# A gated scan ahead of two mixtures of experts: the bound taken into the scan's input, tanh and squares over both halves, the last chunk in two parts

**Trace summary.** How to read it: one execution, slowest core, us unless ns; L and a number is a source line. 1 busy time by engine, 2 the same in 40 slices (tenths; PEclk the granted TensorE clock), 3 DMA queues, 4 the chain that set the end, 5 groups by cost and what they waited for, 6 DMA issues and landing times. The chain is left out here.

```text
span 1373.0 us, 28229 instructions
## 1 busy us (share of the span) xinstructions
PE 1255.2 (91%) x9350; PEld 1174.3 (86%) x9351; DVE 809.7 (59%) x2131; ACT 742.4 (54%) x1363; POOL 391.1 (28%) x541
## 2 busy tenths in 40 slices
PE   4776679968999999999999997799999999999997
PEld 4676657844999999999999995799999999999996
DVE  6889877777566566656666665344345435335332
ACT  7988636552667676767667663343344434334332
POOL 0111100002444344434444443122222222222222
PEclk9989866568999999999999999899999999999999
DMA  7888523202122222213222213513133223111111
GB/s 233 272 276 264 169 89 91 71 24 76 56 78 70 71 77 78 79 63 107 77 77 71 75 43 92 168 39 108 46 103 104 77 74 104 46 42 41 41 43 46
DMA packets 81198, 129.12 MB, mean 94 GB/s; under 512 B 7974, under 2 KB 63919, under 8 KB 81104
## 3 DMA queue, kind: packets, MB, share of 16 engines
q1 hardware_dynamic: 61360, 73.04, 16.7%
q0 software_dynamic: 18656, 53.81, 12.5%
q10 hardware_dynamic: 1088, 1.06, 0.4%
HBM read 94.61 MB, written 35.10 MB: 94 GB/s over the span
## 5 line engine op out<-in xcount | busy, mean ns | idle before, releaser
L977 PE MATMUL ps<-xTh,w1h 128*128 128x256 f32 x1312 | 375.6, 286 | 5.0 <-issue 3.5
L981 PE MATMUL ps<-xTl,w1h 128*128 128x256 f32 x1312 | 372.2, 284 | 0.2 <-DVE xTl L1521 0.2
L978 PE MATMUL ps<-xTh,w1l 128*128 128x256 f32 x1312 | 372.1, 284 | 0.0
L1590 DVE SCALAR_TENSOR_TENSOR hidl<-ps,hidh 128x512 fp32r<-128x512 f32 x328 | 226.0, 691 | 227.2 <-ACT hidh L700 217.9
L700 ACT ACTIVATE hidh<-ps 128x512 fp32r<-128x512 f32 x328 | 195.8, 597 | 247.5 <-PE ps L981 237.8
L977 PEld LDWEIGHTS ps<-xTh,w1h 128*128 128x128 f32 x1312 | 251.8, 192 | 6.1 <-issue 3.9
L978 PEld LDWEIGHTS ps<-xTh,w1l 128*128 128x128 f32 x1312 | 252.0, 192 | 1.7
L981 PEld LDWEIGHTS ps<-xTl,w1h 128*128 128x128 f32 x1312 | 252.2, 192 | 0.6 <-DVE xTl L1521 0.4
L1014 PE MATMUL ps<-w2hl,hidh 128*128 128x512 f32 x672 | 239.0, 399 | 0.0
L998 PE MATMUL ps<-w2hl,hidh 128*128 128x264 f32 x640 | 185.1, 289 | 0.0
L1000 PE MATMUL ps<-w2hl,hidl 128*128 128x264 f32 x640 | 182.1, 284 | 0.0
(11 more groups left out here) (281 smaller groups left out, 2068.8 us busy)
## 6 DMA issues: line engine op xcount, KB each, us to landing
w1st<-in_moe_w_dram SPq DMA_DIRECT2D x20, 1024.0 KB, 5.6
w2room<-in_moe_w_dram SPq DMA_DIRECT2D x19, 1024.0 KB, 5.7
xrow<-y_rows POOLq DMA_DIRECT2D x44, 258.0 KB
arena<-in_r_gate_dram SPq DMA_DIRECT2D x19, 512.0 KB, 4.8
arena<-in_i_gate_dram SPq DMA_DIRECT2D x19, 512.0 KB, 5.9
arena<-in_x_dram SPq DMA_DIRECT2D x19, 512.0 KB, 6.3
h_rows<-w2room POOLq DMA_DIRECT2D x18, 512.0 KB, 4.2
out_dram<-yout,oi POOLq DMA_INDIRECT x86
```

Source lines behind the costliest of these rows:

```text
L977: pe.matmul(o, wh, xTh[:, hf, :], start=(hf == 0), stop=False)
L978: pe.matmul(o, wl, xTh[:, hf, :], start=False, stop=False)
L981: mm = pe.matmul(o, wh, xTl[:, hf, :], start=False, stop=(hf == HB - 1))
L1590: dve.scalar_tensor_tensor(out=hidl[:, 2 * fp:2 * fp + 2, :].rearrange("p c t -> p (c t)"), in0=bank(fp), scalar=0.0, in1=hidh[:, 2 * fp:2 ...
```

**Starting point.**

| | before |
|---|---|
| median of 3 runs | 1374.93 us (1373.61 to 1378.09) |
| span of the profiled execution | 1373.0 us |
| PE busy over the span | 1255.2 us (91%) |
| VectorE busy over the span | 809.7 us (59%) |
| ScalarE busy over the span | 742.4 us (54%) |
| HBM traffic over the span | 94 GB/s |

**Task.**

```python
a_t = np.exp(8.0 * sig_r * log_a_base)            # sig_r, sig_i: sigmoids of r_gate, i_gate
norm = np.sqrt(np.maximum(1.0 - a_t * a_t, 1e-06))
x_gated = norm * sig_i * x
for t in range(S):
    h = a_t[:, t] * h + x_gated[:, t]
    y[:, t] = h
# first mixture: one expert per token by logits y @ w_gate, taken in order of size,
# at most N // E tokens per expert:  relu(x @ w1[e]) @ w2[e]
# second mixture: expert by cosine similarity with expert_emb, output scaled by its softmax weight
```

**Patch.** The bound is no longer an instruction of its own: ScalarE takes the root of 0.25 - 0.25 a*a directly, and a maximum with 0.0005 is the first operation of the multiply that makes the scan's input. Both tanh and the square are one instruction over both halves, the decay is made in place of r's tanh, and the banks of PSUM are ordered by array. r, i and x have a semaphore each for their loads, and TensorE turns an array of both halves before the next array. The small constant loads move from SyncE's queue to ScalarE's. The root of the last chunk, its scan's input, its scan and its products and copies run in two parts, with five groups of products in place of six. The diff, cut to its core:

```diff
@@ -20,6 +20,7 @@
 BLOCK = 256
 SUB = BLOCK // P
 GATE_C = 8.0
+LEAST_NORM = 0.5e-3
 BIG = 3.0e38
 PAST = 2.0 ** 20
 CLOSED = 30000.0
@@ -282,11 +283,11 @@
         consts_dma, tri_made, iota_made = sem("consts_dma"), sem("tri_made"), sem("iota_made")
         const_step, act_step, emb_T = sem("const_step"), sem("act_step"), sem("emb_T")
         consts_ready = sem("consts_ready")
-        rows_loaded = [sem("rows_loaded0"), sem("rows_loaded1")]
+        r_loaded, i_loaded, x_loaded = ([sem(f"{n}{j}") for j in range(2)]
+                                        for n in ("r_loaded", "i_loaded", "x_loaded"))
         r_T, i_T, x_T = sem("r_T"), sem("i_T"), sem("x_T")
         r_free, i_free, x_free = sem("r_free"), sem("i_free"), sem("x_free")
-        decay_done, square_done, q_done, n_done = (sem("decay_done"), sem("square_done"), sem("q_done"),
-                                                   sem("n_done"))
+        decay_done, square_done, n_done = sem("decay_done"), sem("square_done"), sem("n_done")
         input_done, scan_done, mask_done = sem("input_done"), sem("scan_done"), sem("mask_done")
         row_T, row_copied, logits_made = sem("row_T"), sem("row_copied"), sem("logits_made")
         rows_stored = [sem("rows_stored0"), sem("rows_stored1")]
@@ -368,6 +369,11 @@
         GROUPS = len(row_groups(CHUNK))
         assert all(len(row_groups(t)) == GROUPS for t in tiles_of)
 
+        LAST_TILES = tiles_of[-1]
+        LAST_GROUPS = [((0, 0), (0, 1), (0, 2)), ((1, 0), (1, 1), (1, 2)), ((0, 3), (0, 4), (0, 5)),
+                       ((1, 3), (1, 4), (1, 5)), ((0, 6), (1, 6))]
+        assert LAST_TILES == 7 and LOAD == 4
+
         def units_before(s):
 
             return s * (CHUNK // LOAD * HB)
@@ -400,22 +406,15 @@
 
         @block.sync
         def _(sp):
-            sp.dma_start(ap_sb[:, 0, :], a_param.rearrange("(h p) -> p h", p=P),
-                         allow_slow_non_contiguous=True).then_inc(consts_dma, 16)
-            sp.dma_start(turn_gate[:, :, P:P + E], moe_w_gate.rearrange("(h p) e -> p h e", p=P)
-                         ).then_inc(consts_dma, 16)
-            sp.dma_start(emb[:, :], moe2_expert_emb).then_inc(consts_dma, 16)
-            sp.dma_start(tau[:, 0:1], moe2_tau.partition_broadcast(P)).then_inc(consts_dma, 16)
-
             def load_rows(s, par, tiles):
                 for j, n in loads(tiles):
                     if not (isinstance(s, int) and s == 0):
 
                         sp.wait_ge(x_T, units_before(s) - 2 * HB + HB * (j + 1))
-                    for k, a in enumerate((r_f, i_f, x_f)):
+                    for k, (a, loaded) in enumerate(((r_f, r_loaded), (i_f, i_loaded), (x_f, x_loaded))):
                         sp.dma_start(rows_in[:, j, k, 0:n, :],
                                      a[ds(s * CW + j * LW, n * P), :].rearrange("(t p) d -> p t d", p=P)
-                                     ).then_inc(rows_loaded[j], 16)
+                                     ).then_inc(loaded[j], 16)
 
             def load_folds():
                 for i, e in enumerate(fold_expert):
@@ -479,7 +478,10 @@
 
             def store_rows(s, tiles):
                 for hf in range(HB):
-                    pool.wait_ge(row_copied, GROUPS * s + GROUPS // HB * (hf + 1) + 2)
+                    if isinstance(s, int) and s == NS - 1:
+                        pool.wait_ge(row_copied, GROUPS * s + len(LAST_GROUPS) + 2)
+                    else:
+                        pool.wait_ge(row_copied, GROUPS * s + GROUPS // HB * (hf + 1) + 2)
                     pool.dma_start(h_rows[ds(s * CW, tiles * P), hf * P:(hf + 1) * P].rearrange(
                         "(t p) c -> p t c", p=P), rowbuf[:, 0:tiles, hf, 0:P]).then_inc(rows_stored[hf], 16)
 
@@ -612,34 +620,40 @@
             act.activation(ap_sb[:, 3, :], ap_sb[:, 2, :], ACT.Ln).then_inc(act_step, 1)
             act.wait_ge(const_step, 2)
 
+            banks = ps.rearrange("p (b c) -> p b c", c=512)
+
             def half(s, par, j, n):
                 c0, w = j * LW, n * P
-                u = lambda hf: units_before(s) + j * HB + hf
-
+                u = units_before(s) + j * HB
+                decay = a_sb[:, par, :, c0:c0 + w]
+
+                act.wait_ge(r_T, u + HB)
+                act.activation(decay, banks[:, 0:2, 0:w], ACT.Tanh, scale=0.5).then_inc(r_free, HB)
+                act.wait_ge(i_T, u + HB)
+                act.wait_ge(x_free, u + HB)
+                act.activation(th_i[:, :, 0:w], banks[:, 2:4, 0:w], ACT.Tanh, scale=0.5).then_inc(i_free, HB)
+                act.wait_ge(r_free, u + 2 * HB)
                 for hf in range(HB):
-                    act.wait_ge(r_T, u(hf) + 1)
-                    act.activation(th_r[hf][:, 0:w], bank(3 * hf)[:, 0:w], ACT.Tanh, scale=0.5).then_inc(r_free, 1)
-                    act.wait_ge(i_T, u(hf) + 1)
-                    act.wait_ge(x_free, u(hf) + 1)
-                    act.activation(th_i[:, hf, 0:w], bank(3 * hf + 1)[:, 0:w], ACT.Tanh, scale=0.5
-                                   ).then_inc(i_free, 1)
-                    act.wait_ge(r_free, u(hf) + 3)
-                    act.activation(a_sb[:, par, hf, c0:c0 + w], th_r[hf][:, 0:w], ACT.Exp,
+                    act.activation(decay[:, hf, :], decay[:, hf, :], ACT.Exp,
                                    bias=ap_sb[:, 4, hf:hf + 1], scale=ap_sb[:, 4, hf:hf + 1]).then_inc(decay_done, 1)
-                for hf in range(HB):
-                    act.wait_ge(decay_done, u(hf) + 1)
-                    act.activation(q_sb[:, par, hf, c0:c0 + w], a_sb[:, par, hf, c0:c0 + w], ACT.Square
-                                   ).then_inc(square_done, 1)
+                act.wait_ge(decay_done, u + HB)
+                act.activation(q_sb[:, par, :, c0:c0 + w], decay, ACT.Square).then_inc(square_done, 1)
+
+            def root(par, c0, w, squares):
+                act.wait_ge(square_done, squares)
+                act.activation(q_sb[:, par, :, c0:c0 + w], q_sb[:, par, :, c0:c0 + w], ACT.Sqrt,
+                               bias=quarter[:, 0:1], scale=-0.25).then_inc(n_done, 1)
 
             def stage(s, par, tiles):
                 if not (isinstance(s, int) and s == 0):
                     act.wait_ge(scan_done, 2 * s)
                 for j, n in loads(tiles):
                     half(s, par, j, n)
-                w = tiles * P
-                act.wait_ge(q_done, 2 * (s + 1))
-                act.activation(q_sb[:, par, :, 0:w], q_sb[:, par, :, 0:w], ACT.Sqrt, scale=-0.25
-                               ).then_inc(n_done, 1)
+                if isinstance(s, int) and s == NS - 1:
+                    for j, n in loads(tiles):
+                        root(par, j * LW, n * P, CHUNK // LOAD * s + j + 1)
+                else:
+                    root(par, 0, CW, CHUNK // LOAD * (s + 1))
 
             chunks(act, stage)
             act.wait_ge(act_step, 3)
@@ -786,17 +800,18 @@
             pe.wait_ge(tri_made, 4)
             pe.wait_ge(consts_ready, 1)
 
-            def turn_inputs(s, j, n, hf):
-                if hf == 0:
-                    k = 1 if isinstance(s, int) and s == 0 else s + 1
-                    pe.wait_ge(rows_loaded[j], 48 * k)
-                u = units_before(s) + j * HB + hf
-                for a, (free, done) in enumerate(((r_free, r_T), (i_free, i_T), (x_free, x_T))):
-                    pe.wait_ge(free, u + 1)
-                    for t in range(n):
-                        mm = pe.transpose(bank(3 * hf + a)[:, t * P:(t + 1) * P],
-                                          rows_in[:, j, a, t, hf * P:(hf + 1) * P], ident[:, :])
-                    mm.then_inc(done, 1)
+            def turn_inputs(s, j, n):
+                k = 1 if isinstance(s, int) and s == 0 else s + 1
+                u = units_before(s) + j * HB
+                for a, (loaded, free, done) in enumerate(((r_loaded, r_free, r_T), (i_loaded, i_free, i_T),
+                                                          (x_loaded, x_free, x_T))):
+                    pe.wait_ge(loaded[j], 16 * k)
+                    for hf in range(HB):
+                        pe.wait_ge(free, u + hf + 1)
+                        for t in range(n):
+                            mm = pe.transpose(bank(2 * a + hf)[:, t * P:(t + 1) * P],
+                                              rows_in[:, j, a, t, hf * P:(hf + 1) * P], ident[:, :])
+                        mm.then_inc(done, 1)
 
             ones4 = onesb[:, :].unsqueeze(1).to_broadcast([P, 4, P])
 
@@ -818,13 +833,19 @@
 
             def stage(s, par, tiles):
                 for j, n in loads(tiles):
-                    for hf in range(HB):
-                        turn_inputs(s, j, n, hf)
+                    turn_inputs(s, j, n)
                 if not (isinstance(s, int) and s == 0):
                     rows_and_logits(s - 1, CHUNK, 0, GROUPS)
 
             chunks(pe, stage)
-            rows_and_logits(NS - 1, tiles_of[-1], 0, GROUPS)
```

(87 more changed lines are left out.)

**Estimate beforehand.** ScalarE, VectorE and the DMA engines were taken as close limits of the scan chunks, with waits between the two engines. Gains of 11 (chunks) + 2 (start) + 1.5 (tail) = 14.5 us gave 1360.5 us, range 1352 to 1370 us.

**Outcome.** Faster: a run takes 0.57% less time than it did.

The changed kernel takes 1367.16 us (median of 4 runs, 1365.48 to 1370.05) beside 1374.32 us for the kernel before in the same series: a ratio of 0.9943 (0.9927 to 0.9958), 7.2 us less. The forecast was 1360.5 us.

What follows compares the result with a forecast made beforehand.

Steps and rivals of the forecast that it cites:

- VectorE, ScalarE and the DMA engines lie close together as limits of a chunk: Mid first stage: ScalarE busy 90%, VectorE 90%, DMA engines 84%; per chunk they would allow about 13, 12 and 12.6 us.
- the smaller gain: In the chunks: a gain below the forecast because the loads bound them, held more likely than a slowdown; no separate chance.
- The chunks: Ten chunks of the gated scan: each falls from 15.0 to 13.8 us, root to root, 9 x 1.2 = 11 us gained.
- That the bound also stood between the squares and the root: In each chunk: VectorE's bound, 1.4 us a chunk, 13.6 us in all, also stood between squares and square root.
- Merged tanh and squares: ScalarE, each chunk: merging six pairs of instructions saves about 0.1 to 0.2 us each, 0.6 to 1.2 us a chunk.
- The start: Before the first chunk: transposes began at 10.38 us once x landed; earlier loads and r turned alone gain 2 us.
- The tail: Last scan input to last logits, 11.2 us: two parts let TensorE's products run under the second scan, gaining 1 to 2 us.
- tanh over both halves might make the engines take turns: Rival, in the chunks: engines alternate instead of overlapping, 0.8 us more a chunk, 1382 us; slower by over 0.3% given 0.03.

**Why the forecast had the direction right and half the gain missing.**

The main cause of the gain is the removal of the bound from VectorE. With that part alone the kernel took 1366.8 us, beside 1366.7 us for the whole change on the same chip and 1373.6 us before. With the bound put back into the changed kernel it took 1384.0 us, 16.8 us more. So the same 13.6 us of instructions were worth 6.8 us in the one kernel and 16.8 us in the other.

The main located cause of the missing half is the start. The four small constant loads went from SyncE's queue to ScalarE's, where they landed at 9.3 us in place of 5.6. With them alone moved back the changed kernel took 1360.5 us in place of 1367.2, and its first scan input came 3.7 us earlier; the other 3 us of that gain are not located. That 1360.5 us is also the forecast's figure is chance: the forecast reached it with other terms.

Point by point:

- **That VectorE, ScalarE and the DMA engines lie close together as limits of a chunk: half right.** What sets the chunk is VectorE's round of scan input, two scans, four gated inputs and six copies, together with TensorE's products, for which the copies wait. No engine waited for a load between 28 and 155 us, so the smaller gain did not come from the loads, which the forecast held for the likely reason of one. VectorE's waits for products grew from 6.1 us to 12.6 in one profile of the changed kernel and 9.4 in the other. That growth goes with slowed products, of which these profiles have five groups and two: with the bound taken out alone the waits were 7.0 us and with the changed kernel's pause filled 7.0 us, both without a slowed group.
- **The chunks, 11 us expected (15.0 us each down to 13.8, from root to root): right in kind; in size only in one of two profiles, and only from scan input to scan input.** From the first root to the tenth the changed kernel took 4.9 and 8.7 us less than the 135.1 us before, 14.5 and 14.0 us a chunk. From the first scan input to the tenth, which is VectorE's own pace, the kernel before took 138.1 us, the changed one 130.4 and 126.8 us, 7.7 and 11.4 us less. With the bound taken out alone it was 125.8 us, in the fastest of its six runs. That the bound also stood between the squares and the root did not count behind the first chunk: between 28 and 155 us of the kernel before, ScalarE waited 0.4 us in all for a bound ahead of its root.
- **Merged tanh and squares, 0.6 to 1.2 us a chunk on ScalarE: the work was saved, the time was not.** ScalarE's tanh and squares fell from 70.6 to 61.2 us over the ten chunks, 0.9 us a chunk, as forecast. But with both tanh and the square split again the kernel took 1368.3 us, 1.1 us more, and its chunks were no longer (14.2 us). ScalarE's waits for the transposes of r, 10.8 and 7.1 us in the two profiles of the changed kernel, fell to 1.7 instead.
- **The start, 2 us of gain expected: the step that failed.** I took the transposes, which do begin 4.5 us earlier (5.90 us in place of 10.38), for what sets the first chunk, and left out that the constants moved at the same time. ScalarE waited 4.8 us for them, VectorE 4.6 us for ScalarE, and VectorE's setup of 9.1 us then held up the first gated input until 18.66 us in place of 14.47. The first scan input came 1.9 to 2.2 us later than before. The new order is worth something once the constants are out of the way: with them back on SyncE the first scan input stands at 23.19 us, 1.8 us ahead of the kernel before. That is the size of the forecast, but not by its path: the transposes begin at 7.31 us there, and the first gated input still starts at 14.93 us, no earlier than before, since it waits for VectorE's setup; the gain comes between it and the scan input (8.3 us in place of 10.5).
- **The tail, 1 to 2 us of gain expected: wrong in sign, as far as the profiles tell.** From the last scan input to the last logits it took 11.2 and 10.5 us in the two kernels that do the last chunk in one part, and 11.9 to 12.7 us in all six profiles that do it in two. VectorE scans the first part, waits 0.5 us and then 0.8 us for the products ahead of its two copies, scans the second part and waits again, where before the second scan ran while TensorE made products. An earlier root of the first part gained nothing, since VectorE came to it only at 157.32 us, 1.3 us after that root was done. Part of the spread is the clock: the products of the second part took 3.1 us in the profile with 11.9 us and up to 4.0 us in the others. No run undid this part alone, so its cost in the timed total is open.
- **That tanh over both halves might make the engines take turns, 1382 us: it did not come.** With the bound still there, though, the new order is the worse one: 16.3 us a chunk with the bound put back, 15.4 us in the kernel before. There the bounds hold up the copies, the products start later, and in seven of nine chunks they run partly at half clock; where they did not, the chunk took 15.2 us.

The sum was 11 + 2 + 1.5 = 14.5 us. By the first profile of the changed kernel it is 7.7 - 1.9 - 1.5 = 4.3 us up to the last logits, by the second 11.4 - 2.2 - 1.2 = 8.0 us, around the 7.2 us of the medians.

The two profiles differ by TensorE's clock. After a pause of 1.9 us in each chunk, 20 product instructions took 2.9 us at 2.4 GHz and up to 4.25 us when the granted clock fell to half, and the next scan input came up to 1.4 us later. This happened in five chunks of one profile and in two of the other. With the pause filled by products that nobody reads it happened in none, and the chunks were 14.0 us apart; but the timed ratio, 0.9947 (0.9928 to 0.9965), was not better than the changed kernel's 0.9943, though the median was 2.8 us lower. The clock is not shown as a lasting part of the missing gain, nor ruled out.

What stays open: the other 3 us by which the kernel with its constants on SyncE beat the changed one in the timed runs, beyond the 3.7 us at the start, and which part of the rest (order by array, earlier row loads, merged instructions) makes up for the losses at the start and the tail, since without the rest the bound's removal gives the same total. A rival that no run here settles is the clock: the four slowest of the six runs with the bound taken out alone had a mean granted clock of 0.933 to 0.935, all runs of the changed kernel on that chip 0.939 to 0.944. At 0.940 the one took 1363.8 us and the other 1368.1, a single run each.

**What to carry to other kernels.**

When a change removes work from the engine whose round sets the stage, its duration gives the order of the gain, no more: 13.6 us of bounds were worth 6.8 us taken out of one kernel and 16.8 us put back into the other, going by the profiles because the waits and the slowed products fell elsewhere. Work saved on an engine that waits anyway buys little. Read the start of the timeline for every consumer of a moved load, not only for the loads that now go first: a load of 8 KB that arrives 4 us late can cost more than large loads that arrive 2 us early bring. And before splitting the last piece in two, look whether the engine that must do both parts waits for the first; here it did not, and the profiles show 0.7 to 2.2 us more in the tail, which no timed run isolates.

**What the runs showed of the hardware that was not expected.**

- Four loads of 0.5 to 8 KB, issued by ScalarE between 1.1 and 3.3 us while SyncE issued row loads of 512 KB, were complete at 9.3 us (9.3 to 10.4 us in five profiles that issue them so); issued by SyncE ahead of the row loads, at 5.6 us (5.6 to 5.7 us in three).
- With the same program, the number of chunks in which the granted clock fell to half during the products was five in one execution and two in another. A pause of 1.88 us stood ahead of the products in both cases, so the pause alone does not decide it.
- Where a half-clock stretch falls can count for more than how much of it there is: over 28 to 150 us the mean granted clock was 0.90 in the kernel before, where the last 16 product instructions of a group were slowed in none of the eight groups in that stretch, and 0.92 in the one with the bound put back, whose chunks were 0.9 us longer. There a chunk with unslowed products took 15.2 us and one with slowed products 16.0 to 16.7.
